# Counting by four tiles in one product, with a fold, in the routing of a mixture of experts

**Trace summary.** The page is one execution under the profiler, slowest core; times in us unless marked ns, Lnnn a source line. Parts: engine busy times, 40 slices in busy tenths (PEclk is TensorE's granted clock), DMA queues, the critical chain, the costliest instruction groups (busy, mean ns, idle before and its releaser), DMA issues.

```text
span 923.0 us, 18910 instructions
## 1 busy us (share of the span) xinstructions
PE 863.5 (94%) x6955; PEld 780.7 (85%) x6955; DVE 493.3 (53%) x1759; ACT 414.2 (45%) x1178; POOL 433.5 (47%) x442
## 2 busy tenths in 40 slices
PE   3679999999999999999999999949999999999995
PEld 2578888889888998888998898836988899999995
DVE  4756657666555666666665633255665555611111
ACT  5856455554444544555445322104243444555531
POOL 5588433323333232333324122207657687799741
PEclk9999999999999999999999999966999999999998
DMA  6344111111111110111100001015445354566501
GB/s 198 116 148 132 36 58 35 35 42 35 41 36 35 42 24 29 59 35 58 35 19 23 2 1 40 1 44 189 155 118 176 124 180 135 171 188 195 166 32 35
DMA packets 35500, 74.37 MB, mean 81 GB/s; under 512 B 4816, under 2 KB 5072, under 8 KB 35408
## 3 DMA queue, kind: packets, MB, share of 16 engines
q1 hardware_dynamic: 31088, 62.79, 21.4%
q0 software_dynamic: 3072, 9.44, 3.3%
q10 hardware_dynamic: 1248, 0.92, 0.3%
HBM read 63.70 MB, written 9.44 MB: 79 GB/s over the span
## 4 chain that ended last, share of the span: by engine, by line
PE 85%; DVE 8%; issue 2%; POOL 2%; ACT 2%; DMA 1%; ACTq 0%; DVEq 0%; POOLq 0%
PE bank L589 20%; PE bank L576 20%; PE bank L702 11%; PE bank L719 11%; PE bank L555 6%; PE bank L544 4%; PE bank L531 3%; PE bank L627 3%; PE bank L604 1%; PE bank L683 1%; DVE prob L894 1%; DVE hot L1014 1%; PE bank L671 1%; DVE prob L882 1%; DMA w_raw<-moe_w_out 1%
## 5 line engine op out<-in xcount | busy, mean ns | idle before, releaser
L1078 POOL TENSOR_TENSOR h_lo<-hid,h_hi 128x256 fp32r<-128x256 f32 x144 | 106.2, 738 | 317.1 <-ACT h_hi L777 317.0
L777 ACT ACTIVATE h_hi<-hid 128x256 fp32r<-128x256 f32 x144 | 60.0, 417 | 262.6 <-PE bank L589 252.1
L1050 POOL TENSOR_TENSOR w_lo<-ew_stage,w_hi 128x512 fp32r<-128x512 f32 x126 | 158.4, 1287 | 23.7 <-ACT w_hi L814 23.2
L915 DVE TENSOR_SCALAR hid<-bank,alpha 128x256 f32<-128x256 f32 x144 | 69.3, 482 | 147.7 <-PE bank L576 145.6
L589 PE MATMUL bank<-wo_hi,h_hi 128*128 128x512 f32 x288 | 114.2, 397 | 0.0
L589 PE MATMUL bank<-wo_hi,h_lo 128*128 128x512 f32 x288 | 113.5, 394 | 0.0
L589 PE MATMUL bank<-wo_lo,h_hi 128*128 128x512 f32 x288 | 112.7, 391 | 0.0
L576 PE MATMUL bank<-x_hi,wi_hi 128*128 128x256 f32 x576 | 94.7, 287 | 0.0
L576 PE MATMUL bank<-x_lo,wi_hi 128*128 128x256 f32 x576 | 92.9, 284 | 0.0
L576 PE MATMUL bank<-x_hi,wi_lo 128*128 128x256 f32 x576 | 92.7, 283 | 0.0
L576 PEld LDWEIGHTS bank<-x_hi,wi_hi 128*128 128x128 f32 x576 | 85.1, 190 | 7.9
(11 more groups left out here) (144 smaller groups left out, 1921.5 us busy)
## 6 DMA issues: line engine op xcount, KB each, us to landing
ew_stage<-moe_w SPq DMA_DIRECT2D x64, 512.0 KB, 3.8
raw<-qkv SPq DMA_DIRECT2D x40, 384.0 KB, 3.0
y_rows<-w_raw SPq DMA_DIRECT2D x18, 256.0 KB, 2.0
w_raw<-moe_w_in SPq DMA_DIRECT2D x16, 256.0 KB, 3.4
w_raw<-moe_w_out SPq DMA_DIRECT2D x16, 256.0 KB, 2.8
bias<-c_bias ACTq DMA_DIRECT2D x1, 768.0 KB, 5.7
xg<-y_rows,tok_idx POOLq DMA_INDIRECT x24
result<-o_row,tok_idx POOLq DMA_INDIRECT x24, 3.3
```

The costliest lines, as they stand in the source:

```text
L777: s.activation(h_hi[:, n % 2, :], hid[:, n % 2, :], ACT.Copy).then_inc(h_hi_done, 1)
L915: step(v.tensor_scalar(hid[:, k, :], h, 0.0, alpha[:, f:f + 1], ALU.min, ALU.mult))
L1050: eng.tensor_sub(half_of(w1_lo, w2_lo, n, h), ew_stage[:, n % NSTAGE, h * D:(h + 1) * D], half_of(w1_hi, w2_hi, n, h)).then_inc(signal, 1)
L1078: g.tensor_sub(h_lo[:, n % 2, :], hid[:, n % 2, :], h_hi[:, n % 2, :]).then_inc(h_lo_done, 1)
```

**Starting point.**

| what | value |
|---|---|
| median of 3 runs | 927.6 us (925.86 to 927.66) |
| the profiled execution | 924.76 us, span 923.0 us |
| TensorE busy (PE) | 863.5 us, 94% of the span |
| VectorE / ScalarE / GpSimd busy | 493.3 / 414.2 / 433.5 us |
| counts, L627 | 882 products, 606.4 to 786.7 us |
| place, L657 | 144 products, 622.7 to 802.0 us |
| chain that ended last | PE 85%, DVE 8%; L627 has 3% of the span |
| TensorE idle before a count, waiting for `reach` | 12.2 us, 21 times |

**Computes.**

```python
def _moe2_ref(x, w_gate, w1, w2):
    N, D = x.shape                      # 2304, 512
    E = w_gate.shape[1]                 # 8
    cap = N // E                        # 288
    flat = (x @ w_gate).flatten()
    assigned = -np.ones(N, dtype=np.int64)
    counts = np.zeros(E, dtype=np.int64)
    for idx in np.argsort(-flat):
        tok, e = (int(idx) // E, int(idx) % E)
        if assigned[tok] >= 0 or counts[e] >= cap:
            continue
        assigned[tok] = e
        counts[e] += 1
    out = np.zeros((N, D), dtype=np.float32)
    for e in range(E):
        mask = assigned == e
        out[mask] = np.maximum(x[mask] @ w1[e], 0.0) @ w2[e]
    return out
```

**Change tried.** From the third round on (k >= 2), one product takes a block of 128 columns of `reach` (four tiles with 32 thresholds each) against the `chosen` of the same four tiles (32 columns). Five such products replace 18. Their result holds all pairs of four tiles with four tiles; VectorE multiplies it with a mask that keeps the pairs of a tile with itself and adds up four tiles' columns (`row_counts`), and one product with tiled identities (`fold_r`, fp32r) adds up the rows. The plan has a new step, `fold`, two groups after `count`. In the second round the 18 products stay, but each loads 128 columns (three tiles more than it needs; the rows beyond are not read). All rounds' `place` also loads 128 columns in place of 96, and its second part begins one tile earlier. Two more tables are loaded.

```diff
+FOLDED_FROM, GROUP = 2, 4
...
             put("count", k, lev)
+            if k >= FOLDED_FROM:
+                yield from rest(2)
+                put("fold", k, lev)
             yield from rest(WAIT_FULL)
             put("next", k, lev)
...
-        reach = sb("reach", [P, TT, FAN], bf16, top)
+        reach = sb("reach", [P, TT + P // FAN - 1, FAN], bf16, top)
...
-        hot = sb("hot", [P, TT, SLOTS], bf16, top)
+        hot = sb("hot", [P, TT + 1, SLOTS], bf16, top)
...
+        cnt = lambda lev, rows: bank[7][:rows, 504:504 + E]
+        by_group = bank[7][:, 448:448 + GROUP * E]
+        reach_at = lambda i: reach[:, :, :].rearrange("p t n -> p (t n)")[:, i * FAN:i * FAN + P]
+        hot_at = lambda i: hot[:, :, :].rearrange("p t n -> p (t n)")[:, i * SLOTS:i * SLOTS + P]
...
             def experts(stage, k, *more):
-                if stage == "count":
+                if stage == "count" and k >= FOLDED_FROM:
+                    lev, = more
+                    for g in range(-(-TT // GROUP)):
+                        if g in (0, TT // 2 // GROUP):
+                            t.wait_ge(r_reach, 2 * (k * LEVELS + lev) + (g > 0) + 1)
+                        tiles = chosen[:, g * GROUP:min(TT, (g + 1) * GROUP), :].rearrange("p t e -> p (t e)")
+                        done = t.matmul(by_group[:, :min(GROUP, TT - g * GROUP) * E], reach_at(g * GROUP), tiles, start=g == 0,
+                                        stop=(g + 1) * GROUP >= TT)
+                    done.then_inc(r_groups, 1)
+                elif stage == "fold":
+                    lev, = more
+                    t.wait_ge(r_rows, (k - FOLDED_FROM) * LEVELS + lev + 1)
+                    t.matmul(cnt(lev, P), fold_r[:, :], row_counts[:, :], start=True, stop=True).then_inc(r_count, 1)
+                elif stage == "count":
                     (lev,), fan = more, FANS[more[0]]
+                    wide = k > 0
                     for i in range(TT):
-                        if i % (TT // 2) == 0:
-                            t.wait_ge(r_reach, 2 * (k * LEVELS + lev) + 2 * i // TT + 1)
-                        done = t.matmul(cnt(lev), reach[:, i, :fan], chosen[:, i, :], start=i == 0, stop=i == TT - 1)
+                        if i in (0, TT // 2 - (P // FAN - 1 if wide else 0)):
+                            t.wait_ge(r_reach, 2 * (k * LEVELS + lev) + (i > 0) + 1)
+                        done = t.matmul(cnt(lev, P if wide else fan), reach_at(i) if wide else reach[:, i, :fan],
+                                        chosen[:, i, :], start=i == 0, stop=i == TT - 1)
                     done.then_inc(r_count, 1)
...
                 elif stage == "place":
                     for i in range(TT):
-                        if i % (TT // 2) == 0:
-                            t.wait_ge(r_hot, 2 * k + 2 * i // TT + 1)
-                        done = t.matmul(tok, hot[:, i, :], hot_tok[:, i, :, :].rearrange("p g c -> p (g c)"),
+                        if i in (0, TT // 2 - 1):
+                            t.wait_ge(r_hot, 2 * k + (i > 0) + 1)
+                        done = t.matmul(tok, hot_at(i), hot_tok[:, i, :, :].rearrange("p g c -> p (g c)"),
                                         start=i == 0, stop=i == TT - 1)
...
             def experts(stage, k, *more):
                 if stage == "label":
+                    if k == FOLDED_FROM:
+                        v.tensor_copy(fold_r[:, :], fold_c[:, :])
                     if k == 0:
+                        v.memset(reach[:, TT:, :], 0.0)
+                        v.memset(hot[:, TT:, :], 0.0)
...
-                elif stage == "count":
+                elif stage == "count" and k >= FOLDED_FROM:
+                    lev, = more
+                    v.wait_ge(r_groups, (k - FOLDED_FROM) * LEVELS + lev + 1)
+                    step(v.tensor_tensor(own_counts[:, :, :], by_group.rearrange("p (t e) -> p t e", e=E), same_c[:, :, :],
+                                         ALU.mult))
+                    v.tensor_reduce(row_counts[:, :], own_counts[:, :, :].rearrange("p t e -> p e t"), AX.X,
+                                    ALU.add).then_inc(r_rows, 1)
+                elif stage in ("count", "fold"):
                     (lev,), fan = more, FANS[more[0]]
                     v.wait_ge(r_count, k * LEVELS + lev + 1)
```

More of the change, by code:

```diff
@@ L33 @@
 NPIECE = 2 * B * QT
-NCONST, NLATE = 4, 5
+NCONST, NLATE = 4, 7
+FOLDED_FROM, GROUP = 2, 4
 NSTAGE = 4
@@ L388, in build @@
         scale_c = sb("scale_c", [P, LEVELS, P], bf16, top)
+        fold_c = sb("fold_c", [P, P], f32, top)
+        fold_r = sb("fold_r", [P, P], f32r, top)
+        same_c = sb("same_c", [P, GROUP, E], f32, top)
+        own_counts = sb("own_counts", [P, GROUP, E], f32, top)
+        row_counts = sb("row_counts", [P, E], f32r, top)
         full = sb("full", [P, LEVELS], bf16, top)
@@ L421, in build @@
         tall = prob[:, :, :, :].rearrange("p a b c -> p a (b c)").rearrange("p i (d c) -> p i d c", d=DT)
-        cnt = lambda lev: bank[7][:FANS[lev], 504:504 + E]
+        cnt = lambda lev, rows: bank[7][:rows, 504:504 + E]
+        by_group = bank[7][:, 448:448 + GROUP * E]
+        reach_at = lambda i: reach[:, :, :].rearrange("p t n -> p (t n)")[:, i * FAN:i * FAN + P]
+        hot_at = lambda i: hot[:, :, :].rearrange("p t n -> p (t n)")[:, i * SLOTS:i * SLOTS + P]
         reached, thr, pos = bank[6][:, 8:8 + E], bank[6][:, 32:32 + FAN], bank[6][:, 64:64 + 2 * TT]
-        tok = bank[6][:SLOTS, 112:112 + 2 * SG]
+        tok = bank[6][:, 112:112 + 2 * SG]
         first_hi, first_lo = bank[6][:, 128:128 + FANS[0]], bank[6][:, 192:192 + FANS[NHIGH]]
@@ L458, in build @@
         r_reach, r_count, r_full, r_next = (sem(n) for n in ("r_reach", "r_count", "r_full", "r_next"))
+        r_groups, r_rows = sem("r_groups"), sem("r_rows")
         r_winner, r_run, r_pos = (sem(n) for n in ("r_winner", "r_run", "r_pos"))
@@ L967, in experts @@
                                         level_thr.unsqueeze(1).to_broadcast([P, TT // 2, fan]), ALU.is_ge).then_inc(r_reach, 1)
-                elif stage == "count":
+                elif stage == "count" and k >= FOLDED_FROM:
[6 more added lines that the diff above has]
+                elif stage in ("count", "fold"):
                     (lev,), fan = more, FANS[more[0]]
                     v.wait_ge(r_count, k * LEVELS + lev + 1)
-                    v.tensor_scalar((full_e if lev < LEVELS - 1 else full_last)[:fan, :], cnt(lev), CAP - 0.5, None, ALU.is_ge, ALU.max,
+                    v.tensor_scalar((full_e if lev < LEVELS - 1 else full_last)[:fan, :], cnt(lev, fan), CAP - 0.5, None, ALU.is_ge, ALU.max,
                                     accum_out=full[:fan, lev:lev + 1]).then_inc(r_full, 1)
@@ L1017, in experts @@
                     v.wait_ge(r_tok, k + 1)
-                    v.tensor_reduce(tok_idx[:, k, :], tok.rearrange("p (g c) -> p g c", c=2), AX.X, ALU.add).then_inc(r_idx, 1)
+                    v.tensor_reduce(tok_idx[:, k, :], tok[:SLOTS, :].rearrange("p (g c) -> p g c", c=2), AX.X, ALU.add).then_inc(r_idx, 1)
                 elif stage == "split_e" and split_on_dve(2 * k + more[0] + 1) > split_on_dve(2 * k + more[0]):
@@ L1138, in mlp @@
                                      (before[:, :].bitcast(u16), a["c_before"]), (ones[:, :].bitcast(u16), a["c_ones"]),
-                                     (place_c[:, :], a["c_place"])):
+                                     (place_c[:, :], a["c_place"]), (fold_c[:, :], a["c_fold"]),
+                                     (same_c[:, :, :], a["c_same"])):
                         d.dma_start(dst, src).then_inc(d_late, 16)
@@ L1230, in constants @@
         "c_place": place,
+        "c_fold": np.tile(np.eye(FAN, dtype=np.float32), (GROUP, GROUP)),
+        "c_same": np.repeat(np.kron(np.eye(GROUP, dtype=np.float32), np.ones((FAN, 1), np.float32))[:, :, None], E, axis=2),
         "c_steps": bits(steps),
```

**Estimate beforehand.** The prediction took TensorE to bound the kernel from 645 us on. Counts save 6.7 us and placing 1.5 us, fold waits give back 2.8 us: net 5.4 us faster, likeliest 922 us, range 915 to 929.

**Outcome.** New time over old: 1.0077, so slower.

The kernel with the change takes 932.63 us (median of 4 runs, 932.46 to 934.39) against 926.73 us before (median of 4 runs): a ratio of 1.0077, 95% interval 1.0059 to 1.0095. It is slower by 6 to 7 us.

A forecast was written before the change was run, and what follows sets the result against it.

The forecast's parts named there:

- TensorE is full there: From 645 us TensorE sets the time, busy for all 20.00 us from 740 to 760 us; rounds three to seven pay counts in full.
- Two slots of three expert products: Between count and fold: products of 0.14 us cover 0.84 us, against about 0.8 us for the fold's way through VectorE.
- A count costs 0.32 in place of 0.51 us: Rounds three to seven: five wide loads and the fold's weights replace 18 loads; 35 counts save 0.19 us each, 6.7 us.
- Placing gives 1.5 us: The second half of `place`, with 128-column loads, saves 0.22 us in each of some seven rounds.
- The fold makes TensorE wait: Where VectorE is still on an expert's tile, TensorE waits up to 0.5 us; 0.08 us on average over 35 folds, 2.8 us.
- The strongest way to be slower: Each fold stalls TensorE by 0.5 us, 17.5 us against 8.2 us gained, giving 937 us; chance of slower overall 0.19.

**Why the prediction was wrong.**

The forecast was 922 us (915 to 929), faster by 5.4 us; the kernel took 932.63 us against 926.73 us, slower by 0.77% (0.59% to 0.95%).

**The main cause.** The two groups of expert products that the plan lets pass between each count and its fold make each of the rounds three to seven 14 groups longer. By that the gathered rows of experts 3, 4 and 5 (numbered from 0) arrive later in the plan, and half of their turns (transposes with a split into high and low parts) stand right ahead of the expert's first product, where before none did. There the chain TensorE, ScalarE, VectorE, TensorE lies bare, and VectorE, which takes its work in order, has operations of the round ahead of the low part (at the start of expert 3 eleven small ones, 1.9 us). TensorE's waits for these low parts rose from 1.1 to 10.0 us, and after the long ones it ran at half clock: the mean granted clock from 645 to 905 us fell from 0.99 to 0.96, an estimated 0.03 x 260 = 8 us. It is shown by runs: the slots alone, with the old counts, cost 1.40% (941.52 us); the slots with the turns put elsewhere in the plan cost nothing measurable (928.07 us, ratio 1.0009); the whole change with the turns put elsewhere took 922.71 us, 0.42% under the kernel before, while the same move of the turns without the change was 0.33% slower. Of VectorE's queue the Trainium skill, "PSUM — Partial Sum Buffer", section "Engine vs sequencer instructions", says that it is a strict first-in, first-out queue; the trace agrees, with a low part ready at 748.49 us and started at 750.41 us behind eleven small operations.

Point by point:

- *TensorE is full there, so what a count costs is paid in full.* Right for the kernel before, where it is busy for all of the stretch from 740 to 760 us. But the step assumed that it stays full. After the change that stretch is busy for 16.20 of 20.00 us at a clock of 0.83.
- *Two slots of three expert products cover the fold's way through VectorE.* This is the step that failed. They do cover most of it, but the forecast put their own cost at nothing and did not ask what else the plan places by their number. The slots alone made the kernel 1.40% slower.
- *A count costs 0.32 in place of 0.51 us, 6.7 us less in all.* Right in direction, and half the size. A count also delays the products around it. From the product ahead to the second product behind, medians of starts, an old count takes 0.99 us, a group of five 0.49 us and a fold without a wait 0.38 us; with nothing in between it is 0.27 us. So a count cost 0.72 us and now costs 0.22 + 0.11 us, and 35 x 0.39 is 14 us.
- *Placing gives 1.5 us.* A little low: 2 us. From start to start, its products beside the experts took 6.2 us before, 3.9 us in the changed kernel and 4.0 us with the wide blocks alone.
- *The fold makes TensorE wait, 2.8 us in all.* The mechanism was right: in all seven waits that the trace shows for a fold, VectorE had an expert's tile ahead of the fold's operations. Those waits came to 2.8 us. What the forecast left out is the test behind the fold, for which the waits rose from 0.6 to 1.7 us, and waits for the next thresholds, 0.7 us where there had been none.
- *The strongest way to be slower: VectorE regularly late for the fold, 0.5 us each, 937 us.* The time came out on this side, and VectorE was late, but not for the fold: there were seven waits for a fold, the longest 0.6 us, and the long waits were for turned rows.

An account from the traces: counts give 14 us and placing 2 us; TensorE's waits take 13 us (18.3 in place of 5.5 us) and the low clock some 8 us. That makes 5 us of loss, where 6 to 7 us were measured.

With the turns out of the way the forecast's sum is near: the changed kernel with its turns moved is 0.9958 of the kernel before, about 4 us less, and 0.9958 / 1.0033 = 0.9925 of the kernel before with the same move, about 7 us less, of which 2.8 us can be the long wait that this move itself brought there. The forecast was 5.4 us. That it lies between the two is in part luck: the gain of the counts was put at half its size, and the waits were put too low as well.

Open: whether the fold gives anything over wide blocks alone. The wide blocks without a fold, the fold from round five on, and the whole change with moved turns all took 922.4 to 922.7 us; how the fold does with a plan made for it was not tried. That the low clock and the idle time each have their share was read from the trace, not separated by a run. Why a narrow block delays the product ahead of it and the one behind it is not shown.

**What to carry to other kernels.**

In a program whose engines follow one fixed plan, a few waiting steps in a side task are not free because something else fills them: they move everything that the plan places by that task's progress. Before costing such a change, list for each transfer and turn where it stood in the order before and after, and look at what its engines have queued ahead of it there. When a unit that was full shows a new wait, test the plan alone (here the waiting steps without the new work) before blaming the new operations.

**What the runs showed of the hardware that was not expected.**

- Loads of weights in bf16 start 25 ns apart (medians) in blocks of 16, 32 and 128 columns, and 45 ns apart in blocks of 96 columns. So 18 loads took 0.51 us with 32 columns and 0.52 us with 128, and nine loads of 96 columns took 0.48 us, more than ten of 128 columns (0.32 us).
- A count of 18 blocks of 32 columns cost more at its ends than one of 128 columns: the product ahead stood 0.22 us before it in place of 0.14 us, and the product behind 0.54 us after its start in place of 0.47 us. Widening the blocks of counts and `place` with columns that nobody reads made the kernel 0.40% faster.
- An idle stretch of 2.9 us in front of TensorE was followed by a low clock from 751 to 756 us (0.50 granted, the level of 1.2 GHz), in which products of 288 columns started 0.24 us apart in place of 0.13 us.
